# Moving rows of three operands of a float32r attention and two-MLP kernel begin at other places modulo 512 bytes

### Which function is being tuned?

```python
def _attn_ref(q, k, v, tau):                     # q, k, v: 2 x 6016 x 256, float32
    qn = q / (np.linalg.norm(q, axis=1, keepdims=True) + 1e-06)
    kn = k / (np.linalg.norm(k, axis=1, keepdims=True) + 1e-06)
    s = kn.transpose(0, 2, 1) @ qn / tau
    s = s - s.max(-1, keepdims=True)
    a = np.exp(s)
    a /= a.sum(-1, keepdims=True) + 1e-09
    return (v @ a).astype(np.float32)

def _moe_ref(x, w_gate, w_val, w_out):           # 12032 x 256, inner width 1536
    gate = 1.0 / (1.0 + np.exp(-(x @ w_gate)))
    val = x @ w_val
    return (gate * val @ w_out).astype(np.float32)

def _moe2_ref(x, w_in, w_out):                   # 12032 x 256, inner width 2048
    h = x @ w_in
    g = h - np.tanh(h)
    return (g @ w_out).astype(np.float32)
```

### Which lines change?

`vt_hi` and `vt_lo` get a row pitch of 520 floats in place of 512, so that row n begins 32n bytes past a multiple of 512 bytes from the tile's own start. The four rows of `x2_hi` get a pitch of 516 floats and begin at bytes 464, 480, 496 and 0 modulo 512. The four rows of `g1_hi` and `g1_lo` get a pitch of 528 floats and begin at 320, 384, 448 and 0 modulo 512. Each of these tiles grows by 512 bytes per partition, so that those behind them keep their place modulo 512. `x2_lo`, all weights and `g2` are laid out as before. The scratch area that the program reserves for DMAs is given as 8192 bytes. No instruction of the kernel's own is added or taken away.

```diff
+    VT_PITCH = W + 8
@@
-        vt_hi, vt_lo = pair("vt", [P, PRODUCTS, W])
+        vt_rows = pair("vt", [P, PRODUCTS * VT_PITCH + W // 4 - 8 * PRODUCTS])
+        vt_hi, vt_lo = (rows[:, 0:PRODUCTS * VT_PITCH].rearrange(
+            "p (n f) -> p n f", f=VT_PITCH)[:, :, 0:W] for rows in vt_rows)
@@
-        x2_hi, x2_lo = pair("x2", [P, 2, KC, W])
+        x2_rows = sb("x2_hi", [P, 2 * KC * W + P], F32R)
+        x2_hi = x2_rows[:, P - 16:P + 2 * KC * W].rearrange(
+            "p (r a f) -> p r a f", r=2, a=KC)[:, :, :, 4:W + 4]
+        x2_lo = sb("x2_lo", [P, 2, KC, W], F32R)
@@
-        g1_hi, g1_lo = pair("g1", [P, 4, W])
+        g1_rows = pair("g1", [P, 4 * W + P])
+        g1_hi, g1_lo = (rows[:, P - 64:P + 4 * W].rearrange(
+            "p (n f) -> p n f", n=4)[:, :, 16:W + 16] for rows in g1_rows)
@@
-    nc = bacc.Bacc("TRN2", target_bir_lowering=False, num_devices=1)
+    nc = bacc.Bacc("TRN2", target_bir_lowering=False, num_devices=1, dynamic_dma_scratch_size=8192)
```

### What does the profiler show before the change?

The page is one execution under the profiler, slowest core; times in us unless marked ns, Lnnn a source line. Parts: engine busy times, 40 slices in busy tenths (PEclk is TensorE's granted clock), DMA queues, the critical chain, the costliest instruction groups (busy, mean ns, idle before and its releaser), DMA issues.

```text
span 2195.3 us, 33637 instructions
## 1 busy us (share of the span) xinstructions
PE 2185.5 (100%) x11680; PEld 1912.0 (87%) x11680; DVE 1542.1 (70%) x2933; ACT 1284.6 (59%) x2344; POOL 1168.0 (53%) x978
## 2 busy tenths in 40 slices
PE   9999999999999999999999999999999999999998
PEld 8888988888888898899998898888888888889998
DVE  6869865865875776686686586586586677578566
ACT  5645664665665565566565465466466456556555
POOL 1675654564564464465365365356356446446435
PEclk9999999999999999999999999999999999999999
DMA  9868575476376357457557457446536636635645
GB/s 340 296 213 302 183 231 194 141 227 214 129 228 221 127 173 229 161 179 226 198 196 214 181 173 231 163 149 211 190 135 203 197 133 207 201 124 178 241 141 155
DMA packets 275721, 430.03 MB, mean 196 GB/s; under 512 B 199392, under 2 KB 206816, under 8 KB 275552
## 3 DMA queue, kind: packets, MB, share of 16 engines
q1 hardware_dynamic: 267712, 398.81, 55.4%
q0 software_dynamic: 5264, 27.27, 3.3%
q10 hardware_dynamic: 2576, 1.80, 0.3%
HBM read 382.99 MB, written 44.83 MB: 195 GB/s over the span
## 4 chain that ended last, share of the span: by engine, by line
PE 99%; DMA 0%; SPq 0%; DVE 0%; issue 0%; ACT 0%; DVEq 0%
PE up L1652 54%; PE x_acc L1652 21%; PE acc L1652 19%; PE x_acc L1678 4%; SPq L418 0%; DMA ring<-u_records 0%; DMA qk_in<-in_k 0%; PE acc L1703 0%; DVE out_sb L1499 0%; ACT m_copy_a L1199 0%; PE x_acc L1711 0%; PE acc L1711 0%; PE x_acc L1687 0%; PE acc L1687 0%; DVE m_copy_b L1511 0%
## 5 line engine op out<-in xcount | busy, mean ns | idle before, releaser
L756 POOL TENSOR_TENSOR g<-t_sums,g 128x512 fp32r<-128x512 f32 (+1 forms) x384 | 502.4, 1325 | 369.8 <-ACT g L1053 369.6
L746 POOL TENSOR_TENSOR g_lo<-func_out,g_hi 128x512 fp32r<-128x512 f32 (+1 forms) x253 | 313.5, 1269 | 552.9 <-ACT g_hi L988 552.9
L1652 PE MATMUL up<-vt_hi,ring 128*128 128x512 f32 (+1 forms) x1848 | 561.9, 385 | 0.0
L1652 PEld LDWEIGHTS up<-vt_hi,ring 128*128 128x128 f32 x1848 | 347.1, 188 | 62.5
L1652 PE MATMUL up<-vt_lo,ring 128*128 128x512 f32 (+1 forms) x924 | 356.9, 386 | 0.4 <-DMA ring<-u_records 0.3
L1372 DVE TENSOR_TENSOR held<-up,held 128x512 f32<-128x512 f32 (+1 forms) x132 | 89.7, 679 | 352.9 <-PE up L1652 352.9
L1053 ACT ACTIVATE g<-t_sums 128x512 fp32r<-128x512 f32 (+1 forms) x384 | 237.9, 620 | 159.2 <-DVE t_sums L1456 158.9
L1652 PE MATMUL x_acc<-g,ring 128*128 128x256 f32 (+1 forms) x2280 | 303.0, 282 | 0.0
L1652 PE MATMUL up<-x_lo,in_w_hi 128*128 128x512 f32 (+1 forms) x768 | 297.8, 388 | 0.0
L1652 PE MATMUL up<-x_hi,in_w_lo 128*128 128x512 f32 (+1 forms) x768 | 297.3, 387 | 0.0
L1652 PE MATMUL up<-x_hi,in_w_hi 128*128 128x512 f32 (+1 forms) x768 | 295.9, 385 | 0.0
(11 more groups left out here) (264 smaller groups left out, 3636.9 us busy)
## 6 DMA issues: line engine op xcount, KB each, us to landing
ring<-w_sums SPq DMA_DIRECT2D x192, 896.0 KB, 4.6
ring<-u_records SPq DMA_DIRECT2D x132, 896.0 KB, 6.0
d_ring<-d_records SPq DMA_DIRECT2D x70, 512.0 KB, 6.4
qk_in<-in_q SPq DMA_DIRECT2D x29, 384.0 KB, 4.3
u_records<-g POOLq DMA_DIRECT2D x12, 896.0 KB, 10.6
out_rows<-out_sb SPq DMA_DIRECT2D x160, 64.0 KB, 2.0
qk_in<-in_k SPq DMA_DIRECT2D x26, 384.0 KB, 5.3
v_in<-in_v SPq DMA_DIRECT2D x144, 64.0 KB, 2.4
```

The source lines that it names most:

```text
L746: pool.tensor_tensor(g1_lo[:, i, tail(w)], func_out[:, i, 0:w], g1_hi[:, i, tail(w)].bitcast(F32), ALU.subtract).then_inc(g_lo_made, 2 if ...
L756: pool.tensor_tensor(lo[:, cut, half_tail(half)], t_sums[:, first - T1:first - T1 + 2, 0:half], hi[:, cut, half_tail(half)].bitcast(F32), ...
L1652: mm = pe.matmul(psum, a, b, start=start and n == 0, stop=stop and n == 2, skip_group_check=shared_bank)
```

### How fast was the old version?

| what | value |
| --- | --- |
| device time, median of two runs | 2197.24 us |
| span of the profiled execution | 2195.3 us |
| TensorE matmul busy | 2185.5 us (100%), 11680 matmuls |
| TensorE weight load busy | 1912.0 us (87%) |
| VectorE, ScalarE, GpSimd busy | 1542.1 us (70%), 1284.6 us (59%), 1168.0 us (53%) |
| chain that ended last | TensorE 99% |
| longest wait of TensorE | 3.7 us, for the first load of k |
| granted TensorE clock, 1000 to 1200 us | 1.00 |
| memory traffic | 430.03 MB, mean 196 GB/s |

### What did the forecast say?

The prediction took TensorE's distance between matmul starts to bound the kernel. A saving of 4800 x 1 ns = 5 us gave 2192 us, with a range of 2150 to 2212 us.

### Faster or slower?

The edit cost 1.2% of the run time.

The changed kernel takes 2223.09 us (median of two runs, 2221.86 to 2224.32) where the kernel before takes 2197.24 us: a ratio of 1.0119, 95% interval 1.009 to 1.0149. It is 26 us slower. The profiled execution has a span of 2222.5 us beside 2195.3 us.

What follows compares the result with a forecast made beforehand.

Steps and rivals of the forecast that it cites:

- What bounds the kernel: Whole kernel: TensorE is busy for all of the span, so only the distance between matmul starts can move the end.
- 13.3 ns above its columns: Matmuls of 512 columns: starts 226.7 ns apart against 213.3 ns for the columns; the change can act only on this surplus.
- a small saving: Shifted matmuls: moving and weight reads no longer begin at the same place, an estimated 1 ns each, 5 us in all.
- The count of 4800: Matmuls on vt, x2_hi and g1: about 6000, of which some 4800 get a shifted start.
- Who pays: Gain or price was counted only on matmuls with a shifted start: 4800 x 1 ns saved, or 4800 x 3.1 ns lost.
- The narrow tile: 448-column rows starting 256 bytes past a multiple of 512: surplus 16.4 ns, so a start elsewhere does not itself remove it.
- any large gain: Shifted matmuls: if a shift took away the whole surplus, 4800 x 13.3 ns = 64 us would be gained.
- The other side: Rival: each shifted matmul pays 3.1 ns for starting inside a 512-byte block, 15 us in all, making 2212 us.
- the weight change between matmuls: Between matmuls: the 13.3 ns surplus was said to belong mostly to this, as a start elsewhere does not remove it.

### Why was the prediction wrong?

The main cause of the measured outcome is the place of the moving rows relative to the weights, modulo 256 bytes. Before, in every 512-column product, both began at one place modulo 512, and in long stretches the starts stood 226.7 ns apart. With the change, most rows begin elsewhere, and the mean distance rose from 227.5 to 232.1 ns. With all of the change's addresses and its DMA scratch but aligned rows, the kernel took 2198.3 us, a ratio of 0.9999 (0.999 to 1.0009). With the moving rows alone 64 bytes further it took 2219.83 us, with the weights alone 64 bytes further 2221.06 us, and with both and all the rest 64 bytes further 2198.74 us. The other compute engines are not needed for it: products during which all three did nothing took 232.8 ns with the weights alone moved, for 226.7 ns before.

- **What bounds the kernel.** The forecast said that TensorE alone sets the end, through the distance between starts, and that each matmul of 512 columns carries 13.3 ns above its columns. This held: the clock, the matmuls and TensorE's waits (5.0 us in the changed kernel, 4.0 us before) stayed or nearly so, and the 512-column distances grew by 27.4 us in all, where the spans differ by 27.2 us.
- **The step that failed.** The forecast expected "a small saving, where the moving and the weight reads no longer begin at the same place", 1 ns each. The sign was wrong. That both begin at the same place is the cheap case, and leaving it cost 4.8 ns on each of the 4248 shifted products of 512 columns: 20.4 us. The kernel before has one relative place for that width, so its trace had nothing to compare, and the forecast took a side all the same. The count of 4800 was near: it left out that some are of 448 columns, and the kernel has 4248 shifted products of 512 and 840 of 448.
- **Who pays.** The forecast let only products with a shifted row pay or gain. But 1740 products on unshifted rows paid 4.0 ns each, 7.0 us. With the low halves alone 64 bytes further, one product in three, the kernel took 2223.03 us, as long as with the whole change, and 18.1 of the 26.1 us on these products lay on rows that had not moved. With vt alone changed it took 2214.15 us, and g1, laid between the products of vt, took 5.0 us of the 17.2 us on products of 512 columns.
- **The narrow tile as a witness.** The forecast read the narrow tile's surplus, 16.4 ns against 13.3 ns, as the possible price of a start 256 bytes into a block, and took it as evidence against any large gain. The conclusion held, by luck, for the reading did not. With all moving rows 256 bytes further, the 512-column rows cost what they always did (2197.4 us, 0.9995), and the narrow rows, now aligned, still took 204.8 ns. 256 bytes are a full period of the pattern, so the narrow tile's moving rows had an aligned start all along and could say nothing on shifted ones.
- **The other side.** The rival of the forecast, that each shifted matmul pays, was the right direction, and its 2212 us was too low: the price is 4.8 ns and not 3.1 ns, the unshifted neighbours pay as well, and the narrow products do not pay (-0.4 us over 1176). The range ended at this rival's number, and 2223 us lay outside.

The Trainium skill, SBUF — State Buffer, section "Who interferes with whom", gives TensorE two independent read ports, one for the moving operand and one for the weights, and names the port pair that VectorE and GpSimd share as the only source of contention. Taken alone it would make the change free. This case's runs disagree: moving the weights alone by 64 bytes made the kernel 1.0104 times as long, so the distance between these matmuls does depend on where the moving rows and the weights lie to each other. The measurement decides.

What remains open is the mechanism: why the place of the one operand relative to the other costs time. The runs show the relation, its return at 256 bytes, and that neighbours pay. They do not show why the size differs by place, as with 231.0 ns for moving rows 64 bytes further and 233.1 ns for weights 64 bytes further, nor why aligned products between shifted ones pay. Nor does any run show where the 13.3 ns above the columns come from, which the forecast gave mostly to the weight change between matmuls.

### What carries over to other kernels?

Where a kernel is a stream of matmuls back to back, the start of a moving row relative to its weights is a variable of its own: keep the two equal modulo 256 bytes as the default for rows of 512 float32r columns, and keep it so for every operand of a stretch, since one shifted operand in three cost as much as the whole change (1.0116 and 1.0119). Padding a pitch, or putting a small tile between the one operand and the other, can change it unseen; laying the start distances of two traces beside each other, matmul by matmul, shows it at once. The best place depends on the width: 64 bytes off made 256-column products 3.2 ns cheaper with the weights moved, and 448-column ones 3.4 ns cheaper with the moving rows moved, while 512-column ones lost 3.4 to 5.5 ns.

### What did the runs show of the hardware?

- A float32r matmul of 512 columns at a granted clock of 1.00 costs 226.7 ns in the steady state, 13.3 ns above its columns at 2.4 GHz, and one of 256 columns 120 ns, the same 13.3 ns above its 106.7 ns. The Trainium skill, TensorE: Matmul & The Clock Gate, section "Back-to-back issue gap", has N / 2.4 + 2.5 ns for the gap of an isolated matmul at the full clock, from which 215.8 ns is an estimate for 512 columns. The chains here show 226.7 ns (3.40 us / 15), and the measurement decides for this stream, in which each matmul has a weight load of its own.
- The surplus is not a constant. By width and relative place the mean ran from 9.7 ns (256 columns, weights 64 bytes further: 116.4 ns) to 19.8 ns (512 columns, same kernel: 233.1 ns).
- Even with all rows aligned the steady state is not everywhere. In the kernel before, the first 512-column product behind a 256-column one took 232 to 235 ns each time (162 cases), and the products on x2, which alternate with 256-column ones, 228.6 ns on average, where those on g1 took 226.8 ns.
